# The last three down products of an expert MLP, interleaved with the first products of the MLP that follows

## The diff under test

Each pair of products is cut into its two halves, and the first three pairs of block 0 get banks of their own: 1, 2 and 0 for the first product, 6, 7 and 4 for the second. `product(0, 0, 0)` and `product(0, 1, 0)` stand ahead of `down(28)`, `product(0, 2, 0)` ahead of `down(29)`, `product(0, 0, 1)` and `product(0, 1, 1)` ahead of `down(30)`, and `product(0, 2, 1)` behind it. The pair of j = 3 then waits for the copy of the last down product out of bank 5. Before, one whole pair stood ahead of `down(30)` and the others behind it.

```diff
--- before.py
+++ after.py
@@ -469,6 +469,7 @@
 
         NB = NT // 4
         X2_ITEM = 18
+        AHEAD_J = 3
         LAG = 3
         assert ready_item(0) < X2_ITEM and X2_ITEM + 4 < NS - 3
 
@@ -478,11 +479,11 @@
 
         def first_bank(n, j):
 
-            return 1 if (n, j) == (0, 0) else 2 + j % 2
+            return (1, 2, 0)[j] if n == 0 and j < AHEAD_J else 2 + j % 2
 
         def second_bank(n, j):
 
-            return 0 if (n, j) == (0, 0) else 4 + j % 2
+            return (6, 7, 4)[j] if n == 0 and j < AHEAD_J else 4 + j % 2
 
         def m3_buf(i):
 
@@ -2088,26 +2089,25 @@
                 up(i)
                 if i >= LAG:
                     down(i - LAG)
-            for i in range(NS - LAG, NS - 1):
-                down(i)
-
-            def both(n, j0, j1):
+
+            def product(n, j, m):
+                bank = (first_bank, second_bank)[m](n, j)
+                for kc in range(KC):
+                    for x, y in TERMS:
+                        last = mm(psum[:, bank, :], m_half[m][x][:, kc, j * P:(j + 1) * P], x2t[y][:, kc, :],
+                                  start=(kc == 0 and x + y == 0), stop=(kc == KC - 1 and x == 1))
+                return last
+
+            def both(n, j0):
                 if j0 == 0:
                     pe.wait_ge(x2_lo, KC * (n + 1))
-                for j in range(j0, j1):
-                    if n or j >= 2:
+                for j in range(j0, NJ):
+                    if n or j > AHEAD_J:
                         pe.wait_ge(ab_ready, n * NJ + j - 1)
-                    elif j == 0:
-                        pe.wait_ge(th_done, 2 * NS)
-                        pe.wait_ge(xt_lo, NS)
                     else:
                         pe.wait_ge(fy_copied, NS)
-                    for m, bank in ((1, second_bank(n, j)), (0, first_bank(n, j))):
-                        for kc in range(KC):
-                            for x, y in TERMS:
-                                last = mm(psum[:, bank, :], m_half[m][x][:, kc, j * P:(j + 1) * P], x2t[y][:, kc, :],
-                                          start=(kc == 0 and x + y == 0), stop=(kc == KC - 1 and x == 1))
-                    last.then_inc(a_done, 1)
+                    product(n, j, 1)
+                    product(n, j, 0).then_inc(a_done, 1)
 
             def project(n):
                 for t in range(4):
@@ -2121,11 +2121,22 @@
                                       start=(j == 0 and x + y == 0), stop=(j == NJ - 1 and x == 1))
                     last.then_inc(o_done, 1)
 
+            pe.wait_ge(x2_lo, KC)
+            pe.wait_ge(m_split, 2)
+            pe.wait_ge(th_done, 2 * NS)
+            pe.wait_ge(xt_lo, NS)
+            product(0, 0, 0)
+            product(0, 1, 0)
+            down(NS - 3)
+            product(0, 2, 0)
+            down(NS - 2)
             pe.wait_ge(m_split, 4)
-            both(0, 0, 1)
+            product(0, 0, 1).then_inc(a_done, 1)
+            product(0, 1, 1).then_inc(a_done, 1)
             down(NS - 1)
+            product(0, 2, 1).then_inc(a_done, 1)
             for n in range(NB):
-                both(n, 0 if n else 1, NJ)
+                both(n, 0 if n else AHEAD_J)
                 if n == 0:
                     pe.wait_ge(wfold_split, 2)
                 project(n)
```

## The program it belongs to

```python
# expert layer, N=3072, D=384, E=8, F=1024
for e in range(E):
    mask = expert_idx == e
    h = np.maximum(x[mask] @ w1[e], 0.0)      # "up", then ReLU
    out[mask] = gate_w[mask, None] * (h @ w2[e])   # "down"
# second MLP, F=1024
a = x @ w1
b = x @ w2
h = a * b @ w3
return (h @ w_out).astype(np.float32)
```

## Baseline

| | us |
|---|---|
| median of 3 runs (lowest, highest) | 938.24 (938.18, 940.92) |
| the profiled execution, its own time | 936.44 |
| its span in the trace | 934.5 |
| TensorE (PE) busy in the span | 871.3 (93%) |
| VectorE (DVE), ScalarE (ACT), GpSimd (POOL) busy | 485.2, 414.9, 415.3 |
| the last low half of the first x2 block is written (601.06 + 0.69) | 601.75 |
| the last transpose of up products ends (605.96 + 0.72) | 606.68 |
| both halves of the first MLP's second weight are split (587.25 + 6.84) | 594.09 |

### Profiler output for the unedited kernel

One profiled execution on the slowest core, in us unless ns is written; L12 is line 12 of the kernel. 1 busy time (PEld: TensorE's weight loads), 2 busy tenths in 40 slices (PEclk: granted clock), 3 DMA queues, 4 the chain that ended last, 5 costly groups with the idle time before them and its releaser, 6 DMA issues.

```text
span 934.5 us, 17993 instructions
## 1 busy us (share of the span) xinstructions
PE 871.3 (93%) x6386; PEld 769.0 (82%) x6386; DVE 485.2 (52%) x805; ACT 414.9 (44%) x633; POOL 415.3 (44%) x265
## 2 busy tenths in 40 slices
PE   1879999989999997999999999979999999999997
PEld 1668988978988765899999798878989888898987
DVE  4978898988967243555554445622314141413230
ACT  5789889979773521223333232322213131313221
POOL 7556456567554356866598586440000101010101
PEclk9989999999999999999999999989999999999999
DMA  9714534634374248998989998632201002000000
GB/s 238 154 27 87 111 78 88 135 89 96 74 221 185 99 157 280 284 292 262 308 261 280 293 285 243 224 114 43 51 18 40 30 6 63 0 34 1 34 1 34
DMA packets 206666, 124.31 MB, mean 133 GB/s; under 512 B 168592, under 2 KB 192544, under 8 KB 206320
## 3 DMA queue, kind: packets, MB, share of 16 engines
q1 hardware_dynamic: 183328, 61.49, 28.0%
q0 software_dynamic: 10096, 36.23, 11.6%
q10 hardware_dynamic: 13152, 25.38, 7.2%
HBM read 88.00 MB, written 35.06 MB: 132 GB/s over the span
## 4 chain that ended last, share of the span: by engine, by line
PE 70%; ACT 7%; DVE 6%; issue 5%; DMA 5%; POOL 4%; SPq 2%; ACTq 0%; DVEq 0%; POOLq 0%
PE psum L2108 21%; PE psum L2081 11%; PE psum L2120 11%; PE psum L2067 9%; PE psum L468 3%; PE psum L1974 3%; PE psum L1906 3%; DMA arena<-x_by_expert 3%; PE psum L1932 2%; DMA h_turned<-arena 2%; PE psum L1924 2%; PE psum L1943 1%; PE psum L1889 1%; DMA y_dense<-arena 1%; SPq L572 1%
## 5 line engine op out<-in xcount | busy, mean ns | idle before, releaser
L2108 PE MATMUL psum<-x2t,ring 128*128 128x512 f32 x864 | 197.4, 389 | 0.7 <-DVE arena L1704 0.7
L2108 PEld LDWEIGHTS psum<-x2t,ring 128*128 128x128 f32 x864 | 162.0, 188 | 34.4 <-DVE arena L1704 1.0
L2081 PE MATMUL psum<-ring,f_ht 128*128 x744 | 138.3, 341 | 8.8 <-DVE f_ht L1732 8.8
L927 POOL DMA_INDIRECT out_dram<-arena x24 | 23.2, 966 | 275.1 <-ACT arena L1297 268.2
L2081 PEld LDWEIGHTS psum<-ring,f_ht 128*128 128x128 f32 x744 | 132.9, 192 | 13.4 <-issue 11.5
L2067 PE MATMUL psum<-ring,f_xt 128*128 x558 | 133.6, 393 | 6.4 <-DVE f_xt L1726 3.1
L1785 DVE TENSOR_TENSOR ab_f<-psum,a_sb 128x512 f32<-128x512 f32 x48 | 33.2, 691 | 193.4 <-ACT a_sb L1287 193.4
L2067 PEld LDWEIGHTS psum<-ring,f_xt 128*128 128x128 f32 x558 | 104.0, 188 | 29.6 <-issue 8.9
L2120 PE MATMUL psum<-wfold_half,ab 128*128 128x384 f32 x576 | 101.0, 334 | 0.0
L2120 PEld LDWEIGHTS psum<-wfold_half,ab 128*128 128x128 f32 x576 | 100.2, 188 | 0.5
L1287 ACT COPY a_sb<-psum 128x512 f32<-128x512 f32 x48 | 28.2, 587 | 154.4 <-PE psum L2108 146.1
(11 more groups left out here) (186 smaller groups left out, 1418.1 us busy)
## 6 DMA issues: line engine op xcount, KB each, us to landing
stage<-in_moe_w_dram POOLq DMA_DIRECT2D x28, 768.0 KB, 8.3
h_turned<-arena ACTq DMA_DIRECT2D x31, 512.0 KB, 5.9
arena<-h_turned SPq DMA_DIRECT2D x124, 128.0 KB, 4.0
y_dense<-arena ACTq DMA_DIRECT2D x31, 194.0 KB, 5.1
arena<-x_by_expert SPq DMA_DIRECT2D x124, 48.0 KB, 5.2
arena<-in_a_re_dram SPq DMA_DIRECT2D x24, 192.0 KB, 3.9
arena<-in_a_im_dram SPq DMA_DIRECT2D x24, 192.0 KB, 3.8
arena<-in_q_dram SPq DMA_DIRECT2D x24, 192.0 KB, 3.0
```

What stands on the lines that cost most here:

```text
L2081: last = mm(psum[:, 5, 0:DM], f_ht[x][:, j, :], w2_ring[y][:, bass.ds(pr, 1), j * DM:(j + 1) * DM].rearrange("p o c -> p (o c)"), start=(j ...
L2108: last = mm(psum[:, bank, :], m_half[m][x][:, kc, j * P:(j + 1) * P], x2t[y][:, kc, :], start=(kc == 0 and x + y == 0), stop=(kc == KC - 1 ...
```

## A guess before measuring

TensorE was taken to bound the kernel where the change acts. Removing 5.2 us of idle time and 3.2 us of clock loss, less small joins, saves 8.0 us, all reaching the end: 930.2 us, range 928.8 to 933.0.

## On the chip

The edit saved 0.67% of the run time.

| | before | after |
|---|---|---|
| median of 12 runs each (lowest, highest), us | 937.26 (929.07, 943.08) | 929.65 (924.98, 934.13) |
| ratio, 95% interval | | 0.9933 (0.9907 to 0.996) |
| span of the profiled execution, us | 934.5 | 930.9 |
| start of tile 27's down product, us | 605.76 | 610.81 |
| from there to the end of the span, us | 328.74 | 320.09 |

The kernel is faster by 0.7%: 6.3 us of 937.26 by the ratio (3.7 to 8.7), 7.6 us by the medians. One thing has to be known before two traces are compared. The instructions ahead of tile 27's down product are the same in both kernels, yet the profiled execution after reached it 5.05 us later. From there on it was 8.65 us faster, and 8.65 - 5.05 = 3.6 us is the difference of the two spans.

The account below looks back on a forecast made before the run.

Parts of the forecast that it names:

- The path to the end: Behind tile 30: the whole 8.0 us reaches the end; VectorE and ScalarE catch up on two waiting pairs within one pair.
- 3.2 us for the clock: Down products of tiles 28 and 29: 6.00 and 5.87 us would become 4.35, with the clock drops gone.
- 8.0 us: Total gain at the third pair's end, from 644.3 to near 636.3: 5.2 idle and 3.2 clock, less small joins.
- The sum: From tile 27's down product's end: three downs 13.05, three pairs 12.84, plus 0.3 us, to the third pair's end near 636.3.
- The prediction's strongest rival: TensorE's clock stays at 0.50 over the whole new stretch: 13 us more, about 943 us; slower given 0.02.

Follow-up runs that it names:

- The eight traces: Three of the kernel before, two of the changed kernel, one each with surplus matmuls, gap before 29 open, gap before 28 open; 320.05 to 328.74 us from tile 27 on.

## Looking back

### Why the prediction was right, and which of its terms was mis-sized

The prediction was 930.2 us (928.8 to 933.0), and the kernel takes 929.65 us, against 937.26 us before. In what follows, "from tile 27 to the end" is the time from the start of tile 27's down product to the end of the span. The work ahead of it is the same in both kernels, but the time that it took varied by more than the effect.

- **The main cause.** The kernel is faster because TensorE hardly idles any more at the end of the expert layer. Ahead of the down products of tiles 28 and 29 it waited for the copy and split of the hidden values, 2.4 us each time, and behind tile 30's it waited 0.7 us more for the copy of its result. The change puts matmuls of the second MLP into these waits. From the start of tile 27's down product to the end, the kernel before takes 325.64 us where its clock stays up, and the changed one 320.09 and 320.05 us. That is a gain of 5.6 us without any drop of the clock. The waits account for 5.2 of it: 2.37 + 2.37 + 0.71 before, 0.28 after. The other 0.4 us lies at the edges of the waits: products that follow one another start 4.18 us apart, but one with a wait behind it runs its full 4.35 us, and the one behind the wait takes up to 4.45.
- **The path to the end.** The prediction said that all of this reaches the end, since the later products wait for nothing and VectorE and ScalarE catch up within one pair. That was right. The MLP products had no idle time ahead of them afterwards (0.0 us), and the pairs that had piled up while the last down product was awaited were worked off within about 5 us.
- **The term that was mis-sized: 3.2 us for the clock, as if it were always there.** The prediction read from one trace that both down products behind the gaps run partly at the lower of TensorE's two levels, 1.2 instead of 2.4 GHz. Three traces of the unchanged kernel gave two, none and one such product, with equal waits, and 328.74, 325.64 and 327.31 us from tile 27 to the end. Their mean is 327.2, which is 7.2 us more than the changed kernel takes: 5.6 of waits and 1.6 of clock. Over all kernels traced, 5 of 8 open gaps of 2.4 us at this place were followed by a half clock, and none of 8 filled ones. By that share the clock costs about 2.0 us on average (two gaps, five eighths of 1.6 us each), and the gain is 7.6. Both are estimates from few traces. The whole times, 3.7 to 8.7 us, are not sharp enough to choose between them.
- **The half that was right about it.** The prediction read the drop as following the idle time. With the gap before tile 29 alone opened again in the changed kernel, its product took 6.00 us and tile 28's 4.35. With the gap before tile 28 alone opened, tile 28's took 6.00 and tile 29's 4.42. With both gaps filled by matmuls whose results nobody reads, both took 4.43. So the drops stand behind idle time, but idle time doesn't bring one every time.
- **What doesn't decide between one run and another.** DMA traffic doesn't decide it: behind the same gap in two traces of the unchanged kernel the DMA share was 0.93 to 1.03 at a clock of 1.00, and 0.94 at 0.50; and it was 0.00 in a stretch at 0.50 behind the gap before tile 29. The Trainium skill ("TensorE: Matmul & The Clock Gate", Part 1, What's actually happening) says of the start of a kernel that the same kernel shows another number of slow matmuls from run to run. The three traces of before show such a difference in the middle of one. What decides within one run is not shown.
- **Why 8.0 us landed so close.** This is partly luck. The first trace of the unchanged kernel held both drops, and the gain over it from tile 27 on was 8.65 us, more than the 8.0 of the sum. The sum added merged durations, 4.35 and 4.28 us, while the starts of back-to-back pieces lie only 4.18 and 4.12 us apart. It put the end of the third pair 26.2 us behind the end of tile 27's product, and it came after 25.5 (638.43 + 2.25 - 615.16). That is 0.7 us too long, against 0.2 for the two old pairs. This error made the forecast gain smaller, and counting both drops made it larger. The base was high as well: 938.24 us from three runs, where twelve gave 937.26.
- **The way to slower.** The prediction's strongest rival had the clock at 0.50 over the whole new stretch. It did not fall there: 1.00 from 610 to 640 us. The rival's price, 13 us for a total of 943, was too small. It rests on 11 matmuls in 3.00 us, and those 11 reach over both ends of that stretch. The trace has them from 613.66 to 617.28 us, about 0.31 us apart, against 4.18/24 = 0.17 at the full clock. That is 1.8 times and not 1.5, and by this estimate the rival would have stood near 950 us.

### What to carry to other kernels

Where a single buffer makes two products wait on a short copy-and-split chain, put independent matmuls with free banks into the gap. Count on the idle time measured there (here 5.2 of the 5.6 us that every trace shows). What a half clock behind such a gap costs is to be weighed by how often it occurs, and one trace can't tell that: take more traces of the unchanged kernel. When the span varies more than the effect, measure from the first changed instruction to the end.

### What the runs showed of the hardware

The order of the work was the same ahead of tile 27, but its start ranged over 6.6 us, from 604.45 to 611.07. Part of it can be seen in waits within the expert layer. The timeline of TensorE after the change (first trace, 340 to 420 us) has an up product that waited for the weights' split and then ran slow:

```profile
371.48 5.99 PE L2068 MATMUL psum<-ring,f_xt 128*128 x18 [2.16 <-POOL ring L792]
```

And from 500 to 600 us of the same trace, a down product waited longer and ran at the full clock:

```profile
523.31 4.43 PE L2082 MATMUL psum<-ring,f_ht 128*128 x24 [2.67 <-DVE f_ht L1733]
```

So a longer wait is not surely the worse one for the clock: 2.16 us was followed by a half clock and 2.67 us was not. The eight traces together say the same. From 350 to 915 us they hold 20 waits of TensorE of 1.83 to 3.05 us ahead of a product, and at 14 of them the clock fell to its lower level, during the wait or within 1.3 us behind it. It fell nowhere else in that part of the kernel, and not at any wait of 1.82 us or shorter. The attention stage ahead of it has drops too, and they were not followed up.

The first trace of before had no wait of that length at 523 us. Which of its many inputs sets the start of tile 27 was not traced back further.
